# Routing twelve of eighteen token tiles inside the first expert layer instead of after it

## The edit

Twelve tiles (those of the first two blocks) are transposed and multiplied by the routing weights one at a time, in steps 1 to 6 of the up part of the second and of the third block (`tile_at`). PE gets `tile_t` (4 transposes) before m4(n), `tile_l` (4 matmuls) behind m4(n), and `tile_lt` (1 transpose) behind m6(n+1); ACT gets three copies for each tile, all through one bank of PSUM. DVE finds expert and rank of these twelve tiles between its tasks of the third block's down part (`soon`), and PE counts them there (`counts_soon`). POOL gets their gates (`gates(0)`) there too, and scatters the records of six of them when its work for the down part is over. Behind the first layer only the last six tiles are routed, in two groups. The first gathers then go out, and twelve scatters follow them (before: three ahead, fifteen behind). Constants are loaded earlier, the store of the last y block stands behind the first weights of the second layer, and in the third block's down part half of the copies `copy_hidden` to PSUM are gone, DVE reading `hid` there.

```diff
@@ PE
+            def tile_t(i):
+                pe.wait_ge(s_y, max(i + 1, i // (2 * TPH) * 2 * TPH + TPH + 2))
+                wait(pe, s_lgs, i)
...
+                for k in range(KD):
+                    j = nc.tensor.transpose(banks[:, SPOT, k * P:(k + 1) * P], y_sb[:, i, k * P:(k + 1) * P], ident[:])
+                j.then_inc(s_tA, 1)
+            def tile_l(i):
+                pe.wait_ge(s_ytA, i + 1)
+                for k in range(KD):
+                    j = mm(banks[0:2 * EXPERTS, SPOT, 0:P], wroute[:, k, :], y_t1[:, k, :], start=k == 0, stop=k == KD - 1)
+                j.then_inc(s_lA, 1)
+            def tile_lt(i):
+                pe.wait_ge(s_lgtA, i + 1)
+                nc.tensor.transpose(banks[:, SPOT, 0:2 * EXPERTS], lg_t1, ident[0:2 * EXPERTS, 0:2 * EXPERTS]).then_inc(s_ltA, 1)
...
                     m6(n)
+                    if tile_at(n - 1) is not None:
+                        tile_lt(tile_at(n - 1))
...
                         m5(n + 1)
                         m1(n + 1)
+                    if tile_at(n) is not None:
+                        tile_t(tile_at(n))
                     m4(n)
+                    if tile_at(n) is not None:
+                        tile_l(tile_at(n))
                     if not last:
                         m3(n + 1)
@@ ACT
+            def copy_yt(i):
+                act.wait_ge(s_tA, i + 1)
+                wait(act, s_lA, i)
...
+                S.activation(y_t1, banks[:, SPOT, :].rearrange("p (k i) -> p k i", k=KD), ACT.Copy).then_inc(s_ytA, 1)
...
             def up_step(n):
+                if tile_at(n - 1) is not None:
+                    copy_lg(tile_at(n - 1))
                 copy_z(n)
                 gate(n, 0)
                 high_a(n + 2)
+                if tile_at(n - 1) is not None:
+                    copy_lgs(tile_at(n - 1))
                 gate(n, 1)
...
                     copy_m5(n + 1)
                 high_b22(n + 2)
+                if tile_at(n) is not None:
+                    copy_yt(tile_at(n))
@@ POOL
-            scatter_records(range(EARLY))
+            scatter_records(range(2 * EARLY))
+            gates(1)
             pool.wait_ge(s_ids, 1)
             pool.wait_ge(s_ystore, 16 * 2 * BLOCKS)
             for g in range(GROUPS):
...
-            scatter_records(range(EARLY, TILES))
+            scatter_records(range(2 * EARLY, TILES))
```

More of the change, by code:

```diff
@@ L61 @@
 EARLY = 3
+SOON = TILES - 2 * TPH
+THIRD = TILES // 3
 def build(nc, q_t, k_t, k_rows, v_rows, w_moe1, gain, w_route, w_moe2,
@@ L128, in build @@
         offsets = sb_in(c_stack, "offsets", [1, EXPERTS * TILES])
-        onehotB = sb_in(c_stack, "onehotB", [P, EXPERTS, TILES], BF16)
+        PHASES = ((0, SOON), (SOON, TILES))
+        BY = [[P, EXPERTS, t1 - t0] for t0, t1 in PHASES]
+        onehotB = [sb_in(c_stack, f"onehotB{ph}", BY[ph], BF16) for ph in range(2)]
+        soonB = sb_in(c_stack, "soonB", [P, EXPERTS, 1], BF16)
+        soonF = sb_in(c_stack, "soonF", [P, EXPERTS, 1])
+        below = [sb_in(c_stack, f"below{ph}", BY[ph]) for ph in range(2)]
+        expv = [sb_in(c_stack, f"expv{ph}", BY[ph]) for ph in range(2)]
+        work = [sb_in(c_stack, f"work{ph}", BY[ph]) for ph in range(2)]
+        incl = [sb_in(c_stack, f"incl{ph}", BY[ph]) for ph in range(2)]
+        col = sb_in(c_stack, "col", [P, 8, TILES])
+        slot_i = sb_in(c_stack, "slot_i", [P, TILES], U32)
         onesB = sb_in(c_stack, "onesB", [P, P], BF16)
@@ L309, in build, with copied, copies, tile_at @@
         X, Y, Z = (6, 1), 0, 7
-        SIG, VAL, COPY = (2, 3), 5, (7, 1)
+        SIG, VAL, COPY, SPOT = (2, 3), 5, (7, 1), 4
+        COUNT = 1
+        GATE_STEPS = EXPERTS + 3
+        def copied(m):
+            return m // (2 * F1) < BLOCKS - 1 or m % 2 == 0
+        def copies(m):
+            blk, k = m // (2 * F1), m % (2 * F1)
+            return 2 * (F1 - 1) * blk + (k - 1 if blk < BLOCKS - 1 else k // 2)
+        def tile_at(n):
+            blk, f = n // F1, n % F1
+            return 2 * TPH * (blk - 1) + f - 1 if blk > 0 and 1 <= f <= 2 * TPH else None
         DOWN = ((0, 6, 2), (3, 4, 5))
@@ L423, in _ @@
                         store_y(blk - 1)
+                if blk == BLOCKS - 1:
+                    sp.wait_ge(s_m4, N1)
+                    for to, what in ((row_no, c_rowno), (col_no, c_colno), (id_parts, c_idparts), (offsets, c_offsets), (pad_id, c_pad_id)):
+                        sp.dma_start(to[:], what).then_inc(s_lconst, 16)
+                    sp.dma_start(route_c[:], c_route).then_inc(s_const, 16)
+                    sp.dma_start(plan_c[:], c_plan).then_inc(s_const, 16)
+                    sp.dma_start(rec[:], c_ids).then_inc(s_const, 16)
                 for f in range(F1 - 2):
                     weights1_down(n0 + f + 4)
[L426 to L432, removed]
             def weights2_up(row, p):
@@ L566, in _, with route_consts, gates, scatter_records @@
             low_b22(1)
+            def route_consts():
+                pool.wait_ge(s_m4, N1)
+                nc.gpsimd.memset(onesB[:], 1.0).then_inc(s_small, 1)
+                nc.gpsimd.tensor_scalar(belowB[:], tril[:], 1.0, None, ALU.subtract).then_inc(s_small, 1)
+                pool.wait_ge(s_lconst, 16 * 5)
+                nc.gpsimd.tensor_copy(row_noB[:, 0, :], row_no[:]).then_inc(s_small, 1)
+                nc.gpsimd.tensor_copy(pad_idB[:], pad_id[:]).then_inc(s_small, 1)
+            def gates(ph):
+                t, base = slice(*PHASES[ph]), ph * GATE_STEPS
+                pool.wait_ge(s_exp, 2 * ph + 1)
+                for x in range(1, EXPERTS):
+                    total = expv[ph][:, 0, :] if x == 1 else col[:, 4, t]
+                    if x > 1:
+                        pool.wait_ge(s_gates, base + x - 1)
+                    nc.gpsimd.tensor_tensor(col[:, 4, t], total, expv[ph][:, x, :], ALU.add).then_inc(s_gates, 1)
+                pool.wait_ge(s_gates, base + EXPERTS - 1)
+                nc.gpsimd.tensor_scalar(col[:, 4, t], col[:, 4, t], 1e-9, None, ALU.add).then_inc(s_gates, 1)
+                pool.wait_ge(s_exp, 2 * ph + 2)
+                nc.gpsimd.tensor_scalar(col[:, 3, t], col[:, 3, t], 1.0, None, ALU.add).then_inc(s_gates, 1)
+                pool.wait_ge(s_gates, base + EXPERTS + 1)
+                pool.wait_ge(s_const, 16 * (NCONST + 3))
+                nc.gpsimd.tensor_tensor(rec[:, t, 1].bitcast(F32), col[:, 4, t], col[:, 3, t], ALU.mult).then_inc(s_gates, 1)
+                pool.wait_ge(s_rank, ph + 1)
+                nc.gpsimd.tensor_scalar(slot_i[:, t], col[:, 5, t], 1.0, None, ALU.add).then_inc(s_gates, 1)
+                pool.wait_ge(s_gates, base + GATE_STEPS)
+            def scatter_records(tiles):
+                for t in tiles:
+                    pool.indirect_dma_start(
+                        out=table, out_offset=bass.IndirectOffsetOnAxis(ap=slot_i[:, t:t + 1], axis=0),
+                        in_=rec[:, t, :], in_offset=None,
+                        bounds_check=TABLE - 1, oob_is_err=False).then_inc(s_scat, 16)
             for blk in range(BLOCKS):
                 n0 = blk * F1
+                last = blk == BLOCKS - 1
                 for f in range(F1):
@@ L578, in _ @@
                         low_down(n0 + f + 2)
-                    if blk + 1 < BLOCKS and f in DOWN_B:
+                    if not last and f in DOWN_B:
                         low_b(blk + 1, DOWN_B[f])
[L583 to L599, removed]
@@ L607, in _ @@
[L607 to L613, removed]
-            scatter_records(range(EARLY))
+                    if last and f == 0:
+                        route_consts()
@@ L617, in _ @@
+                    if last and f == 5:
+                        gates(0)
+                        pool.wait_ge(s_pad, 32)
+            scatter_records(range(2 * EARLY))
+            gates(1)
             pool.wait_ge(s_ids, 1)
@@ L894, in down_tasks, with link, choose @@
                 return tasks + (LATE_NORM if blk == 1 else [])
+            chain = [0]
+            def link(instr):
+                chain[0] += 1
+                instr.then_inc(s_rt, 1)
+                dve.wait_ge(s_rt, chain[0])
+            E_T, T_E = "p t e -> p e t", "p e t -> p t e"
+            flat = "p e t -> p (e t)"
+            PART_A, PART_B = SOON // THIRD, TILES // THIRD - SOON // THIRD
+            def choose(ph, both):
+                t = slice(*PHASES[ph])
+                link(V.tensor_reduce(col[:, 0, t], both[:, :, 0:EXPERTS], AX.X, ALU.max))
+                V.tensor_tensor(below[ph][:], both[:, :, 0:EXPERTS].rearrange(E_T), col[:, 0:1, t].to_broadcast(BY[ph]),
+                                ALU.subtract).then_inc(s_below, 1)
+                dve.wait_ge(s_below, ph + 1)
+                link(V.scalar_tensor_tensor(out=work[ph][:], in0=below[ph][:], scalar=0.0, in1=route_part(ph, 0), op0=ALU.is_ge, op1=ALU.mult))
+                link(V.tensor_reduce(col[:, 1, t], work[ph][:].rearrange(T_E), AX.X, ALU.max))
```

(141 more changed lines are left out.)

114 lines of the change are left out of this document (43 added, 71 removed).

## The program it belongs to

```python
# x: (2304, 512), the output of the first layer
logits = x @ w_gate                      # (2304, 8)
e_idx = np.argmax(logits, axis=1)
probs = softmax(logits)                  # sum has + 1e-09
gate_w = probs[np.arange(N), e_idx]
eom = 1.0 / (1.0 + np.exp(-(x @ w_output_gate)))
for e in range(E):
    mask = e_idx == e
    h = np.maximum(x[mask] @ w1[e], 0.0)
    out[mask] = gate_w[mask, None] * eom[mask, e, None] * (h @ w2[e])
```

## The kernel as it stood

| what | before |
| --- | --- |
| median of 3 runs | 831.54 us (831.5 to 831.65) |
| the profiled execution's own time | 824.0 us |
| its span in the profile | 822.3 us |
| PE busy | 784.7 us (95%) |
| DVE, ACT, POOL busy | 458.2, 445.5, 437.8 us |
| chain that ended last | PE 79%, POOL 9%, issue 4%, DMA 3%, DVE 2% |
| 300 to 400 us (second block): PE busy | 98.57 of 100 us, granted clock 1.00 |
| 515 to 532 us (routing): PE busy | 12.78 of 17 us, granted clock 0.84 |
| 532 to 540 us: PE busy | 6.57 of 8 us, granted clock 0.70 |
| 540 to 577 us (first routed block): PE busy | 31.56 of 37 us, granted clock 0.95 |

### Its profile

The page is one execution under the profiler, slowest core; times in us unless marked ns, Lnnn a source line. Parts: engine busy times, 40 slices in busy tenths (PEclk is TensorE's granted clock), DMA queues, the critical chain, the costliest instruction groups (busy, mean ns, idle before and its releaser), DMA issues.

```text
span 822.3 us, 15149 instructions
## 1 busy us (share of the span) xinstructions
PE 784.7 (95%) x5053; PEld 699.7 (85%) x5053; DVE 458.2 (56%) x812; ACT 445.5 (54%) x880; POOL 437.8 (53%) x437
## 2 busy tenths in 40 slices
PE   6998899999999999999999999788999999999995
PEld 6887799987899998889999888567888888888884
DVE  3489677776647667436666323544455455545452
ACT  3566566556655555665556456423444545545543
POOL 2579887897848788666786231373122121321221
PEclk9999999999999999999999999889999999999998
DMA  9984032223212243211141123156455455564552
GB/s 317 317 282 149 26 104 77 77 65 95 63 36 78 59 148 112 68 52 39 66 146 47 39 65 119 37 104 156 132 161 184 159 173 161 161 199 145 162 181 91
DMA packets 48364, 99.68 MB, mean 121 GB/s; under 512 B 7489, under 2 KB 8643, under 8 KB 48294
## 3 DMA queue, kind: packets, MB, share of 16 engines
q1 hardware_dynamic: 42934, 87.40, 34.4%
q0 software_dynamic: 4944, 10.96, 4.6%
q10 hardware_dynamic: 432, 0.63, 0.2%
HBM read 89.50 MB, written 10.40 MB: 121 GB/s over the span
## 4 chain that ended last, share of the span: by engine, by line
PE 79%; POOL 9%; issue 4%; DMA 3%; DVE 2%; ACT 1%; POOLq 0%; SPq 0%; ACTq 0%; DVEq 0%
PE banks L1499 10%; PE banks L1501 9%; PE banks L1500 9%; PE banks L1561 6%; PE banks L1562 6%; PE banks L1563 6%; PE banks L1704 5%; PE banks L1703 5%; PE banks L1705 5%; PE banks L1483 4%; PE banks L1484 4%; PE banks L1485 4%; POOL slot_table L610 2%; POOL AL L519 2%; DMA qt<-q_t 2%
## 5 line engine op out<-in xcount | busy, mean ns | idle before, releaser
L1499 PE MATMUL banks<-BH,AH 128*128 128x384 f32 x504 | 170.1, 337 | 4.2 <-DVE g L833 2.4
L1501 PE MATMUL banks<-BH,AL 128*128 128x384 f32 x504 | 169.2, 336 | 0.0
L1500 PE MATMUL banks<-BL,AH 128*128 128x384 f32 x504 | 169.0, 335 | 0.0
L1499 PEld LDWEIGHTS banks<-BH,AH 128*128 128x128 f32 x504 | 95.2, 189 | 6.7 <-DVE g L833 3.1
L519 POOL TENSOR_TENSOR AL<-s_ab,AH 128x1024 fp32r<-128x1024 f32 x36 | 88.6, 2461 | 20.6 <-ACT AH L1139 20.6
L1500 PEld LDWEIGHTS banks<-BL,AH 128*128 128x128 f32 x504 | 95.2, 189 | 0.3
L1501 PEld LDWEIGHTS banks<-BH,AL 128*128 128x128 f32 x504 | 95.1, 189 | 0.0
L533 POOL TENSOR_TENSOR dL<-wraw,dH 128x256 fp32r<-128x256 f32 x72 | 58.0, 826 | 55.9 <-ACT dH L1155 55.6
L1561 PE MATMUL banks<-dH,hidH 128*128 128x512 f32 x216 | 85.0, 393 | 1.9 <-DVE hidL L870 1.0
L1563 PE MATMUL banks<-dH,hidL 128*128 128x512 f32 x216 | 84.3, 390 | 0.0
L1562 PE MATMUL banks<-dL,hidH 128*128 128x512 f32 x216 | 84.2, 390 | 0.0
(11 more groups left out here) (191 smaller groups left out, 1671.7 us busy)
## 6 DMA issues: line engine op xcount, KB each, us to landing
wraw<-w_moe SPq DMA_DIRECT2D x168, 256.0 KB, 3.1
wraw<-w_moe SPq DMA_DIRECT2D x36, 512.0 KB, 3.6
vr<-v_rows SPq DMA_DIRECT2D x15, 320.0 KB, 4.5
qt<-q_t SPq DMA_DIRECT2D x16, 288.0 KB, 5.2
y_rows<-y_sb SPq DMA_DIRECT2D x6, 768.0 KB, 6.0
kt<-k_t SPq DMA_DIRECT2D x15, 288.0 KB, 4.1
kr<-k_rows SPq DMA_DIRECT2D x16, 256.0 KB, 3.3
mask<-c_mask SPq DMA_DIRECT2D x4, 160.0 KB, 5.3
```

What stands on the lines that cost most here:

```text
L1499: mm(to, wh, bh, start=first and k == 0, stop=False, skip_group_check=True)
L1500: mm(to, wh, bl, start=False, stop=False, skip_group_check=True)
L1501: i = mm(to, wl, bh, start=False, stop=k == 1, skip_group_check=True)
```

## Expected

PE was taken to bound the first layer's up parts, a serial routing chain the stretch behind. Costs of 32 + 1 us less 19 us gave 14 us slower, shaded to 12.5 us: 844 us, range 836 to 850 us.

## On the chip

The kernel now needs 1.9% more time.

The changed kernel takes 847.35 us (846.08 to 847.79, 4 runs) against 831.52 us (830.87 to 831.65, 4 runs): 15.8 us more, a ratio of 1.0186 with a 95% interval of 1.017 to 1.0202. The forecast was 844 us, with a range of 836 to 850 us.

The account below looks back on a forecast made before the run.

Parts of the forecast that it names:

- The up steps: Up parts of the first layer, where PE is the limit: the added tile work costs 2.7 us a tile, 32 us for twelve.
- four transposes: Up steps, each tile: four transposes added to PE's program cost 0.49 us.
- wait for the copy: Up steps: PE stands still 1.25 us a tile, as ACT's copy stands behind high_b22, which waits until m4(n) ends.
- the tile's routing matmuls: Up steps: four matmuls a tile cost 0.85 us, between 0.33 and 0.99 us, the group's three tiles being read as overlapped.
- last transpose: Up steps, each tile: the final transpose costs PE 0.09 us.
- counting and the down part: First layer: counting and a slower down part add 1 us.
- The chain behind the layer: Serial routing chain behind the first layer: gives back 19 us, from an earlier first gather and fewer scatters before the table.
- the first gather would go out 15 us earlier: Behind the first layer: first gather near 520 us instead of 534.95 us; four of six groups leaving give 10.9 us.
- three fewer scatters before the table: Between first gather and table: saves 3.8 us, covering most of PE's 3.89 us wait for the second block's tokens.
- The 1.5 us taken off: Whole sum: 14 us slower shaded to 12.5 us, as a PE stall may be shortened by work that then overlaps.
- The rival: Up parts: wait mostly absorbed, four matmuls cost 0.33 us, up parts pay 12 us, near 825 us; faster: 0.10.

## Afterwards

### Why the prediction was right

**The cause.** The kernel is 15.8 us slower because routing twelve tiles one at a time inside up steps that TensorE fills makes each such step 3.1 us longer, 37 us in all, while everything else in the change, above all the routing chain behind the layer, shorter by four groups of tiles, gives back only 20 us. With the tile work alone added to the kernel before, it took 867.72 us, 36.7 us more; all the rest of the change brings it down by 20.4 us to 847.35 us. Some 13 to 15 of the 37 us are pure waiting, caused by one place in ScalarE's order: the copy of the transposed tile stands behind high_b22, the split of a weight block, which waits for the end of m4(n). With the copy put ahead of high_b22 the changed kernel took 831.97 us, as much as the kernel before.

**The up steps, forecast 2.7 us a tile (32 us), measured 3.1 us (37 us).** By the starts in the timeline the terms are these.

| term | forecast | measured |
| --- | --- | --- |
| four transposes | 0.49 us | 0.36 us, and 0.09 us in the product behind them |
| wait for the copy | 1.25 us | 1.16 us (288.62 to 289.78) |
| the tile's routing matmuls | 0.85 us | 0.98 us, and 0.11 us in the product behind them |
| last transpose | 0.09 us | 0.37 us (next product would start at 292.97, not 293.23, and takes 0.28 for 0.17) |

The wait was seen rightly: high_b22 is released by the end of m4(n) in both kernels, whatever stands behind it on ScalarE inherits that time, and TensorE needed the copy directly behind m4(n). The matmuls were too: for three tiles they took 0.99 us in the group (24 instructions in the trace), and for one tile they take 0.98 us (8 instructions), so the group's three strips of output rows did run side by side and the single tile loses that. The Trainium skill, "TensorEngine Tiling (Array Packing)", section "Key Properties", says that different tiles of the array can load weights and multiply in parallel; these two rows agree. What was mis-sized is the small work, above all the last transpose (0.37 us for 0.09): each of the three insertions into the stream also delays or slows the product behind it (the next start comes 0.26 to 0.28 us later, not 0.17 us), and a single transposition of logits, 0.09 us when three stand in a row, costs 0.37 us alone.

**The forecast of 1 us for counting and the down part.** Measured, 1.3 us: the last down part takes 54.24 us in the changed kernel and 52.94 us in the one with only the tile work added.

**The chain behind the layer, forecast 19 us, measured 20.4 us net, or 21.7 us without the 1.3 us of the down part.** The sum was near, and that is luck: its two terms were not. The step that failed is that the first gather would go out 15 us earlier: it went out 11.6 us earlier (16.7 us behind the last y tiles, that is behind the point where VectorE takes the last tiles of the first layer, against 28.3 us). One reason is the dummy product that now stands ahead of the counts; without it the kernel took 844.56 us, and the gather came 14.3 us behind the last y tiles (557.96 - 543.68). The other failed step is the choice of the first gather as the point to count from. With six scatters ahead of the gathers in the kernel before, the first gather went out 3.8 us later and the time stayed (831.91 us, ratio 0.9994).

What the forecast didn't know of is a stop. In three of four traces with the routing of the kernel before, ScalarE stands still in the first routed block (14.33 us in a second trace of that kernel) until the scatters have been issued, and with twelve scatters left out the stop vanished and the kernel took 818.1 us. So the last record scatter is the better point to count from. In the changed kernel it is issued 35.4 us behind the last y tiles (579.34 - 543.98), in the kernel before 50.1 us (555.93 - 505.78): 14.8 us earlier. From there to the transposes of the second block's tokens it takes 20.8 us (600.16 - 579.34) and no longer 28.0 us (583.91 - 555.93). Together that is 22 us by these two traces. The 7.2 us of the second part are about what TensorE waited less for ScalarE, 2.87 us in the changed kernel and 10.33 us in the second trace of the kernel before: in the changed kernel ScalarE had split the block's first hidden product before it stopped, and it stopped for 5.67 us only. Why the stop falls later and is shorter there is not known. Against the first trace of the kernel before, the one that the forecast was read from and the only one without the stop, the changed kernel wins only 15.2 us from the last y tiles to the end (300.4 us for 315.6). The forecast 3.8 us for three fewer scatters before the table rested on a wait of 3.89 us for the second block's tokens that only this trace has.

**The whole sum.** The forecast of 12.5 us was near the measured 15.8 us in part because its errors offset each other: the up steps cost 5 us more than forecast and the chain gave back 1 to 3 us more. The 1.5 us taken off because a stall might be shortened by work that overlaps pointed the wrong way. The wait was 1.16 us for 1.25 us, but in each step, and nothing ran in it.

**The rival.** That TensorE's wait is mostly absorbed, for 825 us, didn't happen: TensorE takes its program strictly in order, so that no later product could run in the wait, and each of the twelve waits is in the trace with 1.0 us. With the wait taken away (the copy put ahead of high_b22) the time was 832 us and not 825 us, since the rest of the tile work costs 2.0 us a tile, 24 us in all.

### What to carry to other kernels

Work that is moved from a serial tail into a stage that the same engine fills costs at least its own time there, and more if it ran packed before and runs singly now: price it per insertion, with the slower product behind it. Before a short producer and consumer pair is threaded through another engine's program, look what the instruction ahead of it on that engine waits for; if its release comes later than the pair's data, put the pair first. And take a second trace before a short wait in one is made a term of a sum: two profiled executions of the same kernel differed here by 8.1 us in one stretch (78.1 and 70.1 us from the end of the first layer to the second routed block's tokens), the one that the wait was read from.

### What the runs showed of the hardware

- ScalarE stood still while POOL issued a row of indirect scatters, one each 1.28 us, though the product it waited for was there (from 3.4 us after its start on in the stop of 14.33 us, the whole time in that of 5.67 us): 14.33 us with fifteen behind the first gathers, 15.61 us with the tile work added (fifteen too), 8.85 us with twelve, 5.67 us in the changed kernel with twelve (6.31 and 5.65 us in its two variants), and none with three. It went on 0.9 us behind the start of the last scatter's issue in the second trace of before, 2.2 us behind it with the tile work added, 3.7 us behind it with six scatters ahead, and 0.1 us before it in the changed kernel. Of the four traces with that kernel's routing only the first had no such stop; its execution took 824.0 us, and none of the 38 timed beside it and the experiments took less than 828.5 us. Leaving out twelve scatters took the stop away, so they have a part in it; the first trace of the kernel before had all fifteen and no stop, so they are not enough by themselves. By what means they act is not shown. The stop lies at the first instructions of ScalarE's loop over routed blocks or in its first pass, and the Trainium skill, "Runtime: NRT & Kernel Launch", section on instruction fetch mechanics, says that a taken branch to a page not held makes an engine fetch it by DMA before going on. No run here shows that a fetch held it: the queues marked instruction moved no packet in the stops of 14.33, 8.85 and 5.67 us, and one of 16 KB in the stop of 15.61 us; for which engine is not known. The loop's first load of a register (the number of blocks) stands at the same place and was not tested either.
- After the stop of 14.33 us TensorE ran at half speed for a time: matmuls 0.43 us apart at a granted clock of 0.50 (the level of 1.2 GHz) up to 562 us, then 0.23 us apart at 1.00 (2.4 GHz) from 564 us on. In the changed kernel the granted clock was 0.50 from 552 to 564 us, behind a stretch of short matmuls with waits between them (TensorE was busy for 2.04 us from 548 to 552 us), and 1.00 from 566 us on. The dummy product's two matmuls fell into this stretch.
